# Questions crossed between the two halves of the lanes, sends by step, and a gate product turned

### What does this kernel compute?

```python
B, H, S, D = 4, 8, 768, 48
k_n = k / (norm(k) + 1e-6)
for t in range(S):
    y[:, :, t] = einsum('bhd,bhde->bhe', q[:, :, t], state)
    v_old = einsum('bhde,bhd->bhe', state, k_n[:, :, t])
    state += beta_t * einsum('bhd,bhe->bhde', k_n[:, :, t], v_t - v_old)
x = y.transpose(0, 2, 1, 3).reshape(3072, 384)
x = ((x @ w1) * (x @ w2) @ w3) @ w_out            # 384 -> 1024 -> 1024 -> 384
logits = x @ w_gate + modality_bias[modality_id]  # 8 experts
e = argmax(logits); g = softmax(logits)[e]
out = g * (relu(x @ W1[e]) @ W2[e])               # 384 -> 1024 -> 384
```

### What does the change do?

- Questions and answers of the second half (x = 1) are written to the lanes of the other head of the pair, so that with x = 1 the output lanes are crossed against the input lanes of the state. The answers are crossed in the same way, since both add up in one place.
- The send undoes the crossing. It now runs once for each step instead of each unit: for each of the step's halves, the second half of the older unit first, four DMAs of 64 tokens' width, instead of four DMAs of 128 for a whole unit. The semaphores count 128 for a unit instead of 64.
- The gate product is computed as rows (8 x 1024, six matmuls with w_gate as the weights), copied from PSUM by ScalarE in two halves and turned by eight transposes in the last piece of turn 0. The pieces are spread differently over turn 0.
- The key transposes (and ScalarE's copy of them) stand right behind the dense piece 1, ahead of the block whole_x instead of behind it.

```diff
         def gates_of(u, at):
-            return range(4 * at, 4 * at + 4) if u == 0 else range(0)
+            return {1: (0,), 2: (1, 2), 3: (3,), 4: (4, 5)}.get(at, ()) if u == 0 else ()
...
-            def send(u):
-                c, b, w = u // B, u % B, u % 2
-                sp.wait_ge(q["y_taken"], u + 2)
-                since(sp, q["x_ready"], KT * c)
-                for o, first, last, k in ((0, 0, 32, 0), (0, 32, D, 1), (1, 0, 16, 1), (1, 16, D, 2)):
-                    row = (o * D + first) * HH % P
-                    sp.dma_start(xT[row:row + (last - first) * HH, k, b * P:b * P + P],
-                                 yT[PAD * o + first:PAD * o + last, b]).then_inc(sent[b], 16)
+            def send(d):
+                sp.wait_ge(q["y_taken"], d + 1)
+                for x, u in reversed(halves_of_step(d)):
+                    c, b = u // B, u % B
+                    since(sp, q["x_ready"], KT * c)
+                    for o, first, last, k in ((0, 0, 32, 0), (0, 32, D, 1), (1, 0, 16, 1), (1, 16, D, 2)):
+                        row, lane0 = (o * D + first) * HH % P, PAD * (o ^ x)
+                        sp.dma_start(xT[row:row + (last - first) * HH, k, b * P + R * x:b * P + R * x + R],
+                                     yT[lane0 + first:lane0 + last, b, :, rows_of(x)]).then_inc(sent[b], 16)
...
-                if live(u - 2):
-                    send(u - 2)
+                if 0 <= u - 1 <= UNITS:
+                    send(u - 1)
...
+            def take_gate_rows(half):                                    # ScalarE
+                act.wait_ge(q["wgo_done"], half + 1)
+                nc.scalar.activation(wgo[:, half * FF // 2:(half + 1) * FF // 2], psum[0:E, UP + half, :], ACT.Copy
+                                     ).then_inc(q["wgo_rows"], 1)
...
+                if u == 0 and at in (2, 4):
+                    take_gate_rows(at // 2 - 1)
...
                 dense(u, 1)                                              # ScalarE
+                if live(u + 1):
+                    take_kT(u + 1)
                 if live(u - 1):
                     take_whole_x(u - 1)
-                if live(u + 1):
-                    take_kT(u + 1)
...
                         for o in range(2):                               # questions
-                            last = mm(y_of(slot_of(d, x))[lanes_of(o), j, :], state[lanes_of(o), u % B, j, :],
+                            last = mm(y_of(slot_of(d, x))[lanes_of(o ^ x), j, :], state[lanes_of(o), u % B, j, :],
                                       kq[lanes_of(o), question_slot(u), x, j, :], start=(j == 0), stop=True,
                                       skip_group_check=True)
...
                         for x, u in halves_of_step(d):                   # answers
-                            mm(y_of(slot_of(d, x))[lanes_of(o), j, :], told[rows_of(x), o * HH + j, :],
+                            mm(y_of(slot_of(d, x))[lanes_of(o ^ x), j, :], told[rows_of(x), o * HH + j, :],
                                am[rows_of(x), 1 + u % RING, o, j, :], start=False, stop=True,
...
                 for n in products:                                       # logit_columns
-                    k, m = n // KT, n % KT
-                    last = mm(psum[:, UP, k * E:(k + 1) * E], woT[:, m, k * P:(k + 1) * P], wg[:, m, :],
+                    half, m = n // KT, n % KT
+                    last = mm(psum[0:E, UP + half, :], wg[:, m, :], woT[:, m, half * FF // 2:(half + 1) * FF // 2],
                               start=(m == 0), stop=(m == KT - 1))
...
+            def logit_transposes():
+                pe.wait_ge(q["wgo_rows"], 2)
+                for k in range(FT):
+                    last = nc.tensor.transpose(psum[:, UP, k * E:(k + 1) * E], wgo[:, k * P:(k + 1) * P],
+                                               planes[0:E, 0:E])
+                last.then_inc(q["wgo_turned"], 1)
...
                 dense(u, 1)                                              # TensorE
+                if live(u + 1):
+                    key_transposes(u + 1)
                 if live(u - 1):
                     whole_x(u - 1)
-                if live(u + 1):
-                    key_transposes(u + 1)
```

More of the change, by code:

```diff
@@ L162, in program @@
         mod_part = sbuf(prep, "mod_part", [P, 2, UNITS, E])
+        wgo = xT[0:E, 0:2, :].rearrange("p k n -> p (k n)")
         prep.close()
@@ L225, in plane64 @@
             return planes64[:, k:k + 1, :].to_broadcast([P, n, R])
-        names = """const_in wprep_in w_out_in w3_in w12_in wgo_done wgo_taken w34_done w34_upper w34_taken
+        names = """const_in wprep_in w_out_in w3_in w12_in wgo_done wgo_rows wgo_turned wgo_taken w34_done w34_upper w34_taken
             key_pad_clear state_clear squared summed rooted root_added
@@ L498, in _ @@
             for b in range(B):
-                sp.wait_ge(sent[b], 64 * C)
+                sp.wait_ge(sent[b], 128 * C)
             sp.wait_ge(q["y_taken"], UNITS + 1)
@@ L622, in _ @@
             for b in range(B):
-                pool.wait_ge(sent[b], 64 * C)
+                pool.wait_ge(sent[b], 128 * C)
             nc.gpsimd.memset(index[:, NO_SLOT, 0:1], 0)
@@ L730, in take_y @@
                     if u >= B:
-                        act.wait_ge(sent[u % B], 64 * (u // B))
+                        act.wait_ge(sent[u % B], 128 * (u // B))
                 for x, u in halves_of_step(d):
@@ L746, in split_x @@
                 for b in range(B):
-                    act.wait_ge(sent[b], 64 * (c + 1))
+                    act.wait_ge(sent[b], 128 * (c + 1))
                 since(act, q["up_b"], FT * c)
@@ L1019, in take_gate @@
             def take_gate():
-                dve.wait_ge(q["wgo_done"], 1)
+                dve.wait_ge(q["wgo_turned"], 1)
                 dve.wait_ge(q["w_out_in"], 16)
@@ L1492, in logit_columns @@
                 for n in products:
-                    k, m = n // KT, n % KT
-                    last = mm(psum[:, UP, k * E:(k + 1) * E], woT[:, m, k * P:(k + 1) * P], wg[:, m, :],
+                    half, m = n // KT, n % KT
+                    last = mm(psum[0:E, UP + half, :], wg[:, m, :], woT[:, m, half * FF // 2:(half + 1) * FF // 2],
                               start=(m == 0), stop=(m == KT - 1))
-                if products[-1] == FT * KT - 1:
-                    last.then_inc(q["wgo_done"], 1)
+                    if m == KT - 1:
+                        last.then_inc(q["wgo_done"], 1)
+            def logit_transposes():
[4 more added lines that the diff above has]
+                last.then_inc(q["wgo_turned"], 1)
             parts = ((0, 0), (0, 1), (1, 0))
@@ L1553, in dense @@
                     logit_columns(gates_of(u, at))
+                if u == 0 and at == 5:
+                    logit_transposes()
                 for n in folds_of(u, at):
```

### Where does the old version spend its time?

How to read it: one execution, slowest core, us unless ns; L and a number is a source line. 1 busy time by engine, 2 the same in 40 slices (tenths; PEclk the granted TensorE clock), 3 DMA queues, 4 the chain that set the end, 5 groups by cost and what they waited for, 6 DMA issues and landing times.

```text
span 914.3 us, 29619 instructions
## 1 busy us (share of the span) xinstructions
PE 841.5 (92%) x12005; PEld 693.1 (76%) x12006; DVE 489.4 (54%) x882; ACT 341.0 (37%) x628; POOL 327.1 (36%) x373
## 2 busy tenths in 40 slices
PE   4999889999999999999999999982699999999995
PEld 3665557788778877877788788881588999989985
DVE  2577657766676677667767732425473333333331
ACT  1444444444644454445535522311442222122220
POOL 6344445454434443444344203902032222222211
PEclk9999988999999999999999999995799999999998
DMA  7434211111121112111211110006501111111111
GB/s 257 131 106 137 84 53 45 41 41 40 40 75 41 40 40 74 41 41 40 75 32 31 26 56 17 35 16 254 215 29 45 44 34 43 41 43 40 37 44 30
DMA packets 44634, 58.35 MB, mean 64 GB/s; under 512 B 8424, under 2 KB 36856, under 8 KB 43616
## 3 DMA queue, kind: packets, MB, share of 16 engines
q1 hardware_dynamic: 40992, 46.15, 16.8%
q0 software_dynamic: 3520, 10.44, 3.7%
HBM read 42.41 MB, written 9.84 MB: 57 GB/s over the span
## 4 chain that ended last, share of the span: by engine, by line
PE 43%; DVE 3%; DMA 2%; issue 2%; POOL 1%; ACT 1%; DVEq 0%; POOLq 0%; ACTq 0%
PE banks L1662 12%; PE banks L1676 11%; PE banks L1515 8%; PE banks L1533 5%; PE banks L1693 2%; DMA xs<-kept_rows,index_now 1%; PE banks L1642 1%; ACT experts L854 1%; PE banks L1453 1%; DVE xr L1005 0%; PE banks L1465 0%; PE banks L1443 0%; DMA out<-ys,index_now 0%; PE banks L1371 0%; PE banks L1325 0%
## 5 line engine op out<-in xcount | busy, mean ns | idle before, releaser
L1515 PE MATMUL banks<-xr,w12r 128*128 128x512 f32 x864 | 222.6, 404 | 0.6 <-DVE xr L1005 0.5
L1515 PEld LDWEIGHTS banks<-xr,w12r 128*128 128x128 f32 x864 | 156.2, 189 | 37.2 <-DVE xr L1005 2.5
L1662 PE MATMUL banks<-experts,kept 128*128 x486 | 123.7, 409 | 8.9 <-DVE experts L1256 8.1
L1676 PE MATMUL banks<-experts,kept 128*128 x624 | 115.1, 340 | 0.0
L1662 PEld LDWEIGHTS banks<-experts,kept 128*128 128x128 f32 x486 | 92.2, 194 | 30.0 <-issue 9.6
L1533 PE MATMUL banks<-kept,hr 128*128 128x392 f32 x576 | 112.1, 346 | 0.0
L1676 PEld LDWEIGHTS banks<-experts,kept 128*128 128x128 f32 x624 | 107.3, 188 | 0.0
L566 POOL TENSOR_TENSOR kb<-keys,beta_sb 128x384 f32<-128x384 f32 x24 | 29.1, 1214 | 210.5 <-PE banks L1475 210.5
L1533 PEld LDWEIGHTS banks<-kept,hr 128*128 128x128 f32 x576 | 100.7, 188 | 2.0
L697 ACT ACTIVATE inv<-banks 128x512 f16<-128x512 f32 x96 | 57.1, 595 | 62.8 <-PE banks L1371 62.3
L931 DVE TENSOR_TENSOR picked<-inv,masks_sb 128x512 f16<-128x512 f16 x96 | 48.5, 505 | 50.4 <-ACT inv L697 49.9
(11 more groups left out here) (160 smaller groups left out, 1296.8 us busy)
## 6 DMA issues: line engine op xcount, KB each, us to landing
raw<-in_moe_w SPq DMA_DIRECT2D x6, 1536.0 KB, 7.6
kq<-in_qT SPq DMA_DIRECT2D x24, 256.0 KB, 2.7
vals<-in_v SPq DMA_DIRECT2D x25, 192.0 KB, 3.3
kept_rows<-rows SPq DMA_DIRECT2D x6, 770.0 KB, 4.8
kraw<-in_k SPq DMA_DIRECT2D x24, 192.0 KB, 2.5
w3T<-in_w3T SPq DMA_DIRECT2D x8, 512.0 KB, 4.7
w<-in_w SPq DMA_DIRECT2D x8, 384.0 KB, 3.9
xT<-yT SPq DMA_DIRECT2D x48, 64.0 KB, 2.3
```

What stands on the lines that cost most here:

```text
L1515: last = mm(psum[:, UP + w, :], w12r[:, p, w, k, j * P:(j + 1) * P], xr[:, r, k, :], start=(k == 0 and p == r), stop=(k == KT - 1 and p == 1))
L1662: last = mm(psum[:, f, :], xsr[:, w, p, k, :], experts[:, bass.ds(slot * (2 * WE) + at, FF // 2)], start=(k == 0 and p == r), stop=(k == K ...
L1676: last = mm(psum[:, 4 + w, 0:DM], hTr[:, p, k, :], experts[:, bass.ds(slot * (2 * WE) + at, DM)], start=(k == 0 and p == r), stop=(k == FT ...
```

### What were the times without the change?

| | |
|---|---|
| median of 3 runs | 916.21 us (916.04 to 917.16) |
| the profiled execution's own time | 916.15 us |
| its span in the trace | 914.3 us |
| PE busy | 841.5 us (92%) |
| VectorE, ScalarE, GpSimd busy | 489.4, 341.0, 327.1 us |
| PE on the chain that ended last | 43% of the span |

### What was expected?

TensorE was taken to bound the kernel through attention and the first dense layers, busy nearly all the time from 138 to 555 us. Sum: 916.2 - 9.6 for the questions, the rest near zero, 906.5 us, range 903.0 to 911.0.

### Faster or slower?

The kernel now needs 1.0% less time.

| | before | after |
|---|---|---|
| median | 916.68 us (4 runs, 916.04 to 918.32) | 907.32 us (4 runs, 907.0 to 907.65) |
| ratio | | 0.9899, 95% interval 0.9884 to 0.9914 |
| profiled execution, span | 914.3 us | 905.9 us |
| PE busy | 841.5 us | 824.7 us |
| PE waits for DVE's transposes, 40 to 560 us | 12.5 us in 12 waits | 20.2 us in 21 waits |

A forecast was written before the change was run, and what follows sets the result against it.

The forecast's parts named there:

- the quadrants: Question matmuls on TensorE: straight lanes use two of four array quadrants, 1.06 us a block; crossed, as long as the answers.
- The size of a block: Question block on TensorE: crossed, it should take as long as the answers, 32 of the same moving width, 0.66 us.
- The count of turns: Question blocks: 0.40 us less in each of 23 full steps and about half in the two half ones.
- the term of the questions: Question blocks on TensorE, crossed to four quadrants: 9.6 us less, the term that carries the sum.
- the rest: All terms besides the questions (answers, gates, key transposes, sends): together near zero.
- Key transposes earlier: Key transposes on TensorE ask earlier for VectorE's result, 0.6 us of wait already: as much as 0.5 us may be lost.
- Gates: Last column piece of turn 0, 1.88 us: eight small transposes should take about half; net 0.5 us gained.
- Sends: SyncE's queue: twice as many sends, half as wide, with slack; a group's last half is sent no later.
- The feared way to the other side: SyncE's doubled send time delays first pieces of six groups about 2 us each, told holds back answers: 918.5 us; slower 0.04.

### Why was the prediction right?

The forecast was 906.5 us in a range of 903 to 911; measured were 907.32.

**The main cause is the quadrants.** Crossed, the questions of the second half write to the other half of the array's columns, so that 32 small matmuls run in four quadrants and not in two. Their block went from 1.06 to 0.63 us, while each matmul kept its 216 ns. With the straight lanes put back into the changed kernel, and all its other edits kept, the block was 1.06 us again and the kernel took 915.37 us, 0.9989 of the kernel before (0.9972 to 1.0005). With the crossing and its sends alone it took 908.95 us, 7.4 us less than before. By the ratios the crossing is worth 0.9% of the time, about 8 us, when the other edits are there. The Trainium skill, "TensorEngine Tiling (Array Packing)", section Tiling Modes, says that a 64x64 tiling gives four tiles that load weights and multiply in parallel. The traces agree, with 0.63 against 1.06 us for the same 32 matmuls, and 0.53 against 0.97 us for their weight loads. Whether the loads or the multiplications set the pace isn't separated by any run.

**The size of a block was read from its neighbour.** The prediction took the answers, which already used four quadrants at the same moving width, as the measure (0.66 us). The block came out at 0.63. This was the step that carried the forecast, and it held.

**The count of turns was too generous.** The prediction took 0.40 us times 24 steps, 9.6 us, as fully gained. Ordinary turns did give 0.4 (21.56 to 21.14 us in the kernel with the crossing alone). But in the turn behind the start of a dense group little came: in the changed kernel 0.11 and 0.12 us in two of three such turns (22.77 to 22.66 and 22.65 us; the third gave 0.44), with the crossing alone -0.02, 0.12 and 0.17. In the first of them (240 to 263 us before, 237 to 260 after) TensorE waited 0.22 us for VectorE's masked scores (am) before and 0.46 after. The waiting block before:

```profile
244.22 0.68 PE L1432 MATMUL banks<-state,kq 48*64 48x48 f32 x32 [0.22 <-DVE am L922]
```

The lines of the changed kernel, ScalarE and VectorE in that turn, show what the wait hangs on:

```profile
234.83 0.71 DVE L947 STREAM_TRANSPOSE corr<-picked 128x512 f16<-128x512 f16 x1
...
235.46 0.51 DVE L1007 TENSOR_TENSOR state<-state,banks 112x384 f32<-112x384 f32 x1
...
236.06 0.60 ACT L741 ACTIVATE yT<-banks 112x512 f32<-112x512 f32 x1 [1.23 <-PE banks L1484]
...
236.68 1.28 ACT L778 ACT_TABLE_LOAD   x1
...
238.22 1.28 ACT L686 ACT_TABLE_LOAD   x1
...
239.51 0.21 ACT L686 ACTIVATE norm<-norm 128x8 f32<-128x8 f32 x1
...
239.75 0.17 DVE L918 TENSOR_SCALAR norm<-norm 128x8 f32<-128x8 f32 x1 [1.59 <-ACT norm L686]
...
240.08 1.28 DVE L931 TENSOR_TENSOR am<-banks,mb 128x512 f32<-128x512 f32 x2
241.42 0.68 PE L1441 MATMUL banks<-state,kq 48*64 48x48 f32 x32 [0.46 <-DVE am L931]
```

VectorE finishes a transpose and then updates the state. ScalarE, which by the program waits for that update, copies the results (yT), and then loads the table for the exponentials and the one for the square root, 1.28 us each. VectorE waits for the root, comes late to the scores, and TensorE waits for them. The transpose at the head of this chain answers a block that TensorE ran ahead of the questions (at 233.11 us, the questions at 233.34). So a shorter question block doesn't shorten the chain. Before, the state update started at 238.23 us, behind the end of the same transpose (238.22), though TensorE's answers were done at 238.17.

So the term of the questions was over-sized: 7.4 us by the run with the crossing alone, about 8 by the run with straight lanes, not 9.6. From turn 6 to 22, 16 turns of 0.4 us would give 6.4; the trace of the crossing alone gives 4.95 and that of the changed kernel 5.05. The group turns explain about 0.9 of the 1.45 us missing in the first and 0.5 of the 1.35 in the second. The rest lies in single turns that differ between the kernels, two of them with a pause of 0.29 and 0.51 us for which the profile names no wait.

**What made up for it isn't settled, and the nearness of the total is partly luck.** The prediction put the rest near zero. By medians the change gave 9.4 us, 1 to 2 more than the crossing, and no run assigns them: the whole change without the early key transposes took 908.06 us, without the turned gates 909.26, with intervals that overlap that of the whole change. In the profiled executions 1.4 us of the 8.4 arise in the experts, where the instructions are the same. TensorE waited there 16.1 us for the gathered rows before, 14.5 after, and 14.1 in the kernel with straight lanes, which has no gain clear of noise to show. So nothing ties that part to the change. With a main term of 7.4 or 8 us the forecast would have been 908 to 909 us, still in its range.

**Key transposes earlier: the prediction feared waits and missed the exchange.** It named a loss of up to 0.5 us for transposes that ask early for VectorE's rest; that wait went from 0.6 to 0.9 us. What it did not see is that the new order packs the blocks between two dense pieces from 3.53 to 3.27 us, and that the 0.26 us come back at once as wait for the transpose of the next level, whose chain over GpSimd and VectorE hadn't become shorter. In the changed kernel the waits for VectorE's transposes were 20.2 us, and 13.0 with the old order put back, at a full turn of 21.19 against 21.13 us.

**Gates: right that it is little, for another reason.** The prediction expected 0.5 us from a shorter last piece. The scores of turn 0 started 1.25 us earlier, since TensorE also reached its full rate at 27.3 us and not behind 35. But from the end of the masked scores (am) to the transpose that TensorE waits for in turn 1, a chain over GpSimd, ScalarE and VectorE takes 8.4 us before and 8.5 after. TensorE came there early, stood for 2.79 us and then ran at half rate for about 3.4 us. By the scores of turn 1 0.42 us were left. Whether the turned gates are worth anything in the median stays open.

**Sends: right that the queue has slack.** In the step at 237 us SyncE needs 5.65 us to issue the eight half-wide sends, where the four wide ones took 2.49. In every fourth step it also stands still in the middle, since the second half of the unit before goes with the first half of a new group, which must wait until VectorE has split the group before (waits of SyncE's queue, changed kernel, 40 to 600 us):

```profile
SPq L437 <- DVE xr L1014: 37.3, 5, 7.9
```

Such a send lasts 12.7 to 13.8 us, and the loads behind it start about 7 us later than behind the others. The prediction doesn't name this wait, and it costs nothing that the traces show: no engine's wait from 40 to 560 us names one of these loads. The kernel with straight lanes has the same sends, and its full turns are as long as before (21.59 against 21.56 us). TensorE's wait for a group's split rows was 0.5 us before and stayed at 0.5 with the crossing and its sends alone; the 1.4 us of the changed kernel are 0.5 again when only the old order of the key transposes is put back. The feared way to the other side, first pieces of a group late and told holding back the answers, did not occur: the waits for told are 0.5 us in two turns.

### What carries over to other kernels?

When many small matmuls alternate between row groups, look at where they write as well: if input lanes and output lanes always go together, only two of four quadrants are in use, and writing one half of the work to the opposite lanes cost nothing here that the runs could measure, since a later DMA undid it. Size such a step by the length of a block (start of the first to start of the next block) from a neighbour that already uses all quadrants, and multiply by the turns in which TensorE, and not a chain over other engines, sets the pace. Here, reordering that only packed the busiest engine closer between two fixed points of another engine's chain turned into wait.

### What did the runs show of the hardware?

- TensorE's rate fell behind some of the waits of the first turns and not behind others, and the length of the wait doesn't tell them apart. In the changed kernel it fell after waits of 2.79, 1.85 and 2.17 us (blocks at 39.8, 79.9 and 120.6 us) and not after 2.23 and 2.19 us (60.4 and 101.3). In the one before it fell after 2.32 and 1.91 us (100.4 and 121.2) and not after 1.98 (60.8). Behind a fall the granted clock of the next 3.4 to 3.6 us reads 0.52 to 0.63, and 1.00 where there was none, and the next four fold matmuls (w3 @ w_out) took 2.5 to 3.0 us instead of 1.58. Three stretches of the changed kernel (from and to, length, PE busy with its count, PEclk, DMA share, GB/s):

```profile
39.50:43.00 3.50, 3.20 (x20) 0.52 0.00 0
79.80:83.40 3.60, 3.50 (x36) 0.59 0.41 128
101.20:104.00 2.80, 2.71 (x53) 1.00 0.90 297
```

  Granted clocks of 0.52 and 0.59 mean that most of the stretch ran at the lower of the two levels, 1.2 GHz. Because these falls land in different turns in each profile, the marks of the first six turns move by one or two microseconds between kernels, and are a poor place to read a small effect.
- In the first 31 us before, the granted clock reads 1.00 while the wide pairs take 0.64 us instead of 0.42 and the scores 1.99 instead of 1.10. In the changed kernel wide pairs of the same 0.64 us stand in a stretch that reads 0.62 (22 to 27 us). The length of a known block told the rate there, and the clock column of the kernel before did not.
- Halving the width of a DMA from yT to xT didn't halve its issue. The four sends of a unit (two of 64 and two of 32 KB) mostly took 2.5 us on SyncE's queue, 0.62 each; eight of half the width took 5.1 to 6.6 us where no wait lay between them, 0.63 to 0.83 each. The median from issue to landing went only from 2.3 to 1.9 us.
